# Starting the moving tiles of a fused attention and expert kernel at multiples of 128 bytes, and other operands for its warming products

**Profiler page.** One profiled execution on the slowest core, in us unless ns is written; L12 is line 12 of the kernel. 1 busy time (PEld: TensorE's weight loads), 2 busy tenths in 40 slices (PEclk: granted clock), 3 DMA queues, 4 the chain that ended last, 5 costly groups with the idle time before them and its releaser, 6 DMA issues.

```text
span 1307.8 us, 15519 instructions
## 1 busy us (share of the span) xinstructions
PE 1295.0 (99%) x5706; PEld 1067.3 (82%) x5706; DVE 655.3 (50%) x1014; ACT 455.3 (35%) x737; POOL 37.7 (3%) x32
## 2 busy tenths in 40 slices
PE   8999999999999999999999999999999999999998
PEld 7878888888888888888888888888888888889888
DVE  6776544544554554554454455455455455445333
ACT  5453533333332333333333333333333333333322
POOL 0000500000000000000000000000000000000000
PEclk9999999999999999999999999999999999999999
DMA  9910000100100100010010010010010001000000
GB/s 345 315 57 1 1 1 1 33 0 0 32 0 0 32 0 0 8 24 0 0 32 0 0 32 0 0 32 0 0 25 7 0 0 28 1 1 17 1 17 13
DMA packets 60569, 34.43 MB, mean 26 GB/s; under 512 B 50816, under 2 KB 54144, under 8 KB 60544
## 3 DMA queue, kind: packets, MB, share of 16 engines
q1 hardware_dynamic: 60544, 34.09, 8.9%
HBM read 27.92 MB, written 6.16 MB: 26 GB/s over the span
## 4 chain that ended last, share of the span: by engine, by line
PE 98%; DVE 1%; DMA 0%; SPq 0%; POOL 0%; issue 0%; ACT 0%; DVEq 0%
PE ps L661 21%; PE ps L662 21%; PE ps L663 21%; PE ps L779 10%; PE ps L780 10%; PE ps L781 10%; PE ps L727 3%; PE ps L687 1%; DMA qk<-in_k 0%; PE ps L696 0%; PE ps L703 0%; SPq L250 0%; POOL small L296 0%; PE ps L713 0%; DVE w_lo_v L442 0%
## 5 line engine op out<-in xcount | busy, mean ns | idle before, releaser
L596 DVE TENSOR_TENSOR h<-ps,h 128x512 f32<-128x512 f32 (+1 forms) x288 | 196.1, 681 | 328.0 <-PE ps L663 322.2
L390 ACT ACTIVATE h_hi<-h 128x512 fp32r<-128x512 f32 (+1 forms) x288 | 179.6, 624 | 406.9 <-DVE h L596 405.3
L384 ACT ACTIVATE h<-ps 128x512 f32<-128x512 f32 (+1 forms) x288 | 169.9, 590 | 402.5 <-PE ps L663 402.5
L601 DVE TENSOR_TENSOR h_lo<-h,h_hi 128x512 fp32r<-128x512 f32 (+1 forms) x288 | 195.4, 679 | 131.0 <-ACT h_hi L390 127.1
L779 PE MATMUL ps<-h_hi,w_hi_o 128*128 128x512 f32 (+1 forms) x576 | 225.9, 392 | 0.0
L780 PE MATMUL ps<-h_lo,w_hi_o 128*128 128x512 f32 (+1 forms) x576 | 225.8, 392 | 0.0
L781 PE MATMUL ps<-h_hi,w_lo_o 128*128 128x512 f32 (+1 forms) x576 | 225.3, 391 | 0.0
L592 DVE TENSOR_TENSOR h<-ps,h 128x512 f32<-128x512 f32 (+1 forms) x144 | 98.0, 681 | 165.5 <-ACT h L384 164.8
L781 PEld LDWEIGHTS ps<-h_hi,w_lo_o 128*128 128x128 f32 x576 | 110.8, 192 | 23.0
L779 PEld LDWEIGHTS ps<-h_hi,w_hi_o 128*128 128x128 f32 x576 | 110.2, 191 | 23.6
L780 PEld LDWEIGHTS ps<-h_lo,w_hi_o 128*128 128x128 f32 x576 | 110.1, 191 | 21.9
(11 more groups left out here) (111 smaller groups left out, 1321.6 us busy)
## 6 DMA issues: line engine op xcount, KB each, us to landing
v_in<-in_v SPq DMA_DIRECT2D x44, 128.0 KB, 3.2
out<-out_sb SPq DMA_DIRECT2D x44, 128.0 KB, 2.6
qk<-in_q SPq DMA_DIRECT2D x10, 512.0 KB, 7.6
qk<-in_k SPq DMA_DIRECT2D x10, 512.0 KB, 9.1
w_raw_g<-in_moe_w_gate SPq DMA_DIRECT2D x6, 512.0 KB, 7.9
w_raw_v<-in_moe_w_val SPq DMA_DIRECT2D x6, 512.0 KB, 8.0
w_raw_o<-in_moe_w_out SPq DMA_DIRECT2D x6, 512.0 KB, 9.0
qk<-in_q SPq DMA_DIRECT2D x3, 256.0 KB, 2.9
```

The lines of the kernel that those rows point to most:

```text
L384: nc.scalar.activation(h[:, slot, 0:w], ps[:, GATE[slot], 0:w], ACT.Sigmoid).then_inc(sig_done, 1)
L390: nc.scalar.activation(h_hi[:, part, 0:w], h[:, slot, 0:w], ACT.Copy).then_inc(hi_done, 1)
L596: nc.vector.tensor_tensor(h[:, slot, 0:w], ps[:, VALUE[slot], 0:w], h[:, slot, 0:w], ALU.mult).then_inc(h_done, 1)
L601: nc.vector.tensor_tensor(h_lo[:, part, 0:w], h[:, slot, 0:w], h_hi[:, part, 0:w].bitcast(F32), ALU.subtract).then_inc(lo_done, 1)
```

**Starting point.**

| | us |
|---|---|
| time, median of 3 runs (lowest to highest) | 1309.73 (1309.46 to 1310.09) |
| span of the profiled execution | 1307.8 |
| TensorE busy with matmuls | 1295.0 (99%), 5706 of them |
| TensorE loading weights | 1067.3 (82%) |
| VectorE busy | 655.3 (50%) |
| ScalarE busy | 455.3 (35%) |
| GpSimd busy | 37.7 (3%) |

**Reference program.**

```python
qn = q / (norm(q, axis=tokens) + 1e-6); kn = k / (norm(k, axis=tokens) + 1e-6)
a  = softmax(kn.T @ qn / tau)              # 256 x 256
x  = v @ a                                 # 6016 x 256
xn = x / sqrt(mean(x*x, -1) + 1e-6) * rms_g
x  = (silu(xn @ w_gate1) * (xn @ w_val1)) @ w_out1      # 256 -> 1536 -> 256
y  = (sigmoid(x @ w_gate2) * (x @ w_val2)) @ w_out2     # 256 -> 1536 -> 256
```

**Patch.**

`sb("align", [P, 24])` allocates 96 bytes that nobody uses, behind `small`. `a_hi` and all tiles after it move up by 96 bytes and begin at multiples of 128 bytes, like the weights. The warming products get a second argument: their stationary operand begins `at` floats into the weight's row, so at 64, 16, 48 and 96 bytes past a multiple of 128; their moving operand stays at 0. The first group has 12 + 11 products in place of 18.

```diff
         small = sb("small", [P, 64])
+        sb("align", [P, 24])
         a_hi = sb("a_hi", [P, CC, C], F32R)
...
-            def keep_warm(n):
+            def keep_warm(n, at):
 
                 for _ in range(n):
-                    nc.tensor.matmul(ps[:, Y[1], 0:JG * P], w_hi["g1"][:, 0, 0:P], w_hi["g1"][:, 0, 0:JG * P],
+                    nc.tensor.matmul(ps[:, Y[1], 0:JG * P], w_hi["g1"][:, 0, at:at + P], w_hi["g1"][:, 0, 0:JG * P],
                                      start=True, stop=True)
...
-            keep_warm(18)
+            keep_warm(12, 16)
+            keep_warm(11, 4)
             pe.wait_ge(a_lo_done, CC)
             make_x(0, xs)
-            keep_warm(6)
+            keep_warm(6, 12)
             sum_squares(0)
             pe.wait_ge(ones_r_done, 1)
-            keep_warm(10)
+            keep_warm(10, 12)
             spread_rms(0, xs)
-            keep_warm(12)
+            keep_warm(12, 24)
```

**Outcome.** Change in run time: -2.2%.

The changed kernel took 1280.61 us (median of 4 runs, 1280.57 to 1280.63), the kernel before 1309.91 (4 runs, 1309.46 to 1310.24): a ratio of 0.9777, 95% interval 0.9763 to 0.9791. That is 29.3 us less; the forecast was 1278 and so 31.7 less, with a range of 1271 to 1289.

A forecast was written before the change was run, and what follows sets the result against it. TensorE's product stream was taken as the bound: count times start-to-start distance. Terms 18.1 + 14.0 + 0.2 - 0.05 - 0.1 - 0.1 save 32.0 us; span 1275.8 plus 1.9 gives 1277.7, say 1278, range 1271 to 1289.

The forecast's parts named there:

- The reading of `ones_r`: `ones_r` at 0, `xs` at 32: its median 398 against `a_hi`'s 389 was taken to show that unequal starts cost time.
- Layer 1, 18.1 us: Blocks 0 to 10, 2376 products with 512 columns: 234.3 to 226.7 ns each, 18.1 us saved.
- Layer 2, 14.0 us: 2376 products from 234.9 to 229.0 ns on average, `up` at 228.5 and strided `down` at 230: 14.0 us saved.
- `make_x`, put at 0: `make_x` products in the loop had equal starts already, so nothing saved: 0 us.
- The forecast's own range, 1272 to 1284: Total in us with layer 2's `down` from 227 to 237 ns and `up` from 226.7 to 231.
- The warming products, 0.1 + 0.1 us: Costs: first group running into `make_x`, 0.1 us; 18 later products on the path at 234 rather than 227 ns, 0.1.
- No new wait: TensorE's waits stay four or fewer, all before 86 us; side chains in the loop have 2.9 and 3.4 us of room.
- The mechanism: Loading the next weights from SBUF hinders the streaming product when their starts within 128 bytes differ: 227 against 234 ns.
- A: Rival: layer 2 also reaches 226.7 ns, the 8-byte step costing nothing; 37.6 us saved, 1272; chance 0.14.
- B: Rival: the stream does not change, the 7 ns come from something other than starts; 1310; chance 0.08.
- C: Rival: layer 2 never settles, `up` 231, `down` 236 ns, 1286; chance 0.16, plus 0.03 if layer 1 fails too, 1297.
- D: Rival: slower, equal starts make each product with weights pay 237 ns; 11 us lost, 1321; chance 0.04.

The follow-up runs named there:

- e1: Changed kernel with the old warming products, so the 96 bytes of padding alone: 1280.37 us, ratio 0.9778 to the kernel before.
- e2: Changed kernel without the padding, so the new warming products alone: 1310.02 us, ratio 0.9999 to the kernel before.
- e3: Padded kernel with old warming products, weights and all that follows moved up 32 bytes: 1280.62 us, ratio 0.9777.
- e7: Padded kernel with old warming products, w_out2 turned on the chip so layer 2's `down` loads contiguous weights: 1274.23 us, ratio 0.9721.
- e8: Same turned w_out2, without the padding, tiles at 32 and weights at 0: 1310.13 us, ratio 1.0002.
- e4: Padded kernel, first warming group replaced by sixteen groups of 40 products, one pair of starts each: equal starts 226.7 ns, stride of two floats 233.3.
- e10: Padded kernel with eight groups of 40 warming products, some alternating two pairs of starts: alternating groups 230.0 to 236.7 ns, (0,0) groups 226.7.
- (4,0): Warming group in the padded kernel, stationary operand 4 floats into the tile, moving at 0: 226.7 ns entered from (0,0), 233.3 from the slow (8,0).
- the alternating group: Padded kernel's warming products taking turns, starts (stationary, moving, in floats) (8,0) and (0,8), run twice: 236.7 and 230.0 ns.
- (8,0): Warming group in the padded kernel, stationary operand 8 floats into the tile, moving at 0; used as the slow pair before others: 233.3 ns.

**Why the prediction was right, and where it was off.**

- **The bound**: right. The stream of products sets the time, and the relation of the two starts sets its distance; e1, e2 and e3 show it each from another side.
- **The reading of `ones_r`**: right, but the row was a weaker proof than it was taken for. Its 398 was put down to its own unequal starts alone; with equal starts it still read 393, since the products ahead of it count too. Only e7 against e8, 389 and 400 behind the same neighbours, shows what its own starts do.
- **Layer 1, 18.1 us**: 17.8. In the changed kernel 63 of its 1584 `up` distances are above 229 ns: 18 in block 0, near the waits and the one-column products, and 45 of a step's first or last product, right beside a strided `down` of layer 2. With contiguous `down` weights (e7) the 45 are gone.
- **Layer 2, 14.0 us**: 11.3, the mis-sized term. Three pieces, all times 2376 or its parts. `down` was put at 230, between two rows of other pairs, and was 233.2: 2.5 us. The distance before was taken from four steps, 234.9, and was 234.5 over all: 1.0 us; the four steps were among the slower ones. `up` was put at 228.5 and was 228.0: 0.8 us back. The error in `down` was to add a price for the stride, 3 ns from the narrow block, to 226.7. e4 shows that prices do not add: the stride at equal starts costs 6.7 with 512 columns, and in the changed kernel's narrow block the strided products are even the faster ones (1.04 / 6 = 173 against 2.11 / 12 = 176; 173.9 against 175.8 over all of the block's layer 2), where I had said that 177 and 174 would stay.
- **`make_x`, put at 0**: 0.3 us saved. Its 132 wide products had equal starts before as well, and still went from 229.6 to 227.1 ns on average.
- **The forecast's own range, 1272 to 1284**: its upper end is a wrong sum. With `down` at 237 and `up` at 231 layer 2 averages 233.0, saves 1.9 x 2376 = 4.5 us, and the time is 1287.
- **The warming products, 0.1 + 0.1 us**: about right. From the first of them to `make_x` it was 5.41 us before and 5.56 after. The padding alone is 0.24 us faster than the whole change, which is less than its own runs differ (1280.08 to 1282.76).
- **No new wait**: right. One trip of the side chains after the change: the squares are added, the diagonal is written (DVE), and TensorE reads them:

```profile
1009.75 0.68 DVE L497 TENSOR_TENSOR scratch<-scratch 128x512 f32<-128x512 f32 x1
...
1022.62 0.68 DVE L510 TENSOR_TENSOR xs_lo<-ident,rinv_lo 128x512 fp32r<-128x512 f32 x1
```

```profile
1013.24 0.79 PE ps L688 x8
...
1026.56 0.46 PE ps L697 x2
```

  2.8 and 3.3 us of room against 2.9 and 3.4 before.
- **The mechanism**, a load of the next weights against the current stream, is not shown. The Trainium skill's "PE and ACT never wait on anyone" (page "SBUF — State Buffer", section "Who interferes with whom") stands beside two read ports of TensorE that it calls independent, so by it the starts of the two operands could not matter. The measurement decides: the same instructions take 226.7 ns with the padding and 234.3 without (e1, e2). But a cause other than the two reads meeting would give these numbers too, and e10 shows that neither simple form of the collision explains the groups. What stays open is which reads meet, if it is reads that meet, and why some pairs have two rhythms.
- **The rivals**: A falls, since the stride did cost (233.2). B falls with the result and e1. Of C, the 233.2 of `down` lies about halfway between the forecast's 230 and its 236, but `up` recovered after one product and took 228.0, not 231. D did not happen.

**What to carry to other kernels.**

Where a stream of fp32r products bounds a kernel, look at the distance from start to start and compare the same shape under different operands: a constant difference of a few ns may point to addresses. Then let stationary and moving tiles start a multiple of 512 bytes apart, all of them, and keep the stationary ones contiguous; a few small tiles ahead of the large ones can undo it. Multiples of 512 are what these runs had; whether multiples of 128 do, they do not show. A mean from a few steps of such a stream is not the stream's mean (234.9 against 234.5 here): count over a whole pass.

**What the runs showed of the hardware that I had not expected.**

- Distances settle into rhythms: 226.7 ns for 512 columns and 173.3 for 384 with equal starts. The difference, 53.3 ns for 128 columns, is the 2.4 GHz of the full granted clock. At 448 columns the equal pair took 202.7, which is 2.7 above that line.
- The same pair of operands can run at two speeds for 40 products, depending on what ran ahead: (4,0) at 226.7 and 233.3, the alternating group at 236.7 and 230.0.
- In the last 30 of its 40 products no group changed rhythm, and the repeated slow pair (8,0) was at 233.3 each time.
- A strided `down` group slows its neighbours as well: the `up` product right behind it takes 230.8 ns and the one right ahead of it 230, against 226.7.
